# Layer norm statistics of batches 1 to 3 as fp32r passes on high and low halves, with a shared split of u and a new order of calls

**Profiler page.** How to read it: one execution, slowest core, us unless ns; L and a number is a source line. 1 busy time by engine, 2 the same in 40 slices (tenths; PEclk the granted TensorE clock), 3 DMA queues, 4 the chain that set the end, 5 groups by cost and what they waited for, 6 DMA issues and landing times.

```text
span 469.3 us, 6542 instructions
## 1 busy us (share of the span) xinstructions
PE 449.2 (96%) x2486; PEld 408.8 (87%) x2486; DVE 224.3 (48%) x491; ACT 191.2 (41%) x411; POOL 103.1 (22%) x104
## 2 busy tenths in 40 slices
PE   3969989999999999999999999999999999999997
PEld 3948768699998998889999988889999998998996
DVE  2576687877762453457633561465751105621101
ACT  3375686686421741545422342354621115430111
POOL 4023516495200200132500000043520003420000
PEclk9998999999999999999999999999999999999999
DMA  7391111315000000500000000000000000000000
GB/s 223 125 264 46 40 62 47 119 50 143 3 0 1 0 18 0 159 16 2 0 1 1 0 18 0 17 1 17 0 1 17 1 15 1 1 17 0 18 17 15
DMA packets 16356, 17.35 MB, mean 37 GB/s; under 512 B 9727, under 2 KB 13763, under 8 KB 16325
## 3 DMA queue, kind: packets, MB, share of 16 engines
q1 hardware_dynamic: 16325, 16.93, 12.0%
HBM read 14.70 MB, written 2.23 MB: 36 GB/s over the span
## 4 chain that ended last, share of the span: by engine, by line
PE 92%; ACT 3%; DVE 2%; DMA 1%; issue 1%; POOL 1%; SPq 0%; ACTq 0%; POOLq 0%
PE spatial L1545 50%; PE front L1545 21%; PE hidden L1545 21%; DMA early<-kT 1%; DVE turned L1062 0%; ACT early L569 0%; ACT early_next L532 0%; ACT early_next L531 0%; POOL v_lo L377 0%; ACT L670 0%; POOL wq_lo L342 0%; DVE early_next L1064 0%; ACT w_hi L478 0%; DVE h_lo L1198 0%; ACT q_next L514 0%
## 5 line engine op out<-in xcount | busy, mean ns | idle before, releaser
L1545 PE MATMUL spatial<-w_hi,v_hi 128*128 128x352 f32 (+1 forms) x384 | 132.0, 344 | 0.0
L1545 PE MATMUL spatial<-w_hi,v_lo 128*128 128x352 f32 (+1 forms) x384 | 125.6, 327 | 0.0
L1545 PE MATMUL spatial<-w_lo,v_hi 128*128 128x352 f32 (+1 forms) x384 | 125.4, 327 | 0.0
L1545 PEld LDWEIGHTS spatial<-w_hi,v_hi 128*128 128x128 f32 x384 | 72.1, 188 | 3.8 <-POOL v_lo L377 0.2
L1545 PEld LDWEIGHTS spatial<-w_lo,v_hi 128*128 128x128 f32 x384 | 72.3, 188 | 3.4
L1238 DVE TENSOR_TENSOR late<-spatial,late 128x352 f32<-128x352 f32 (+1 forms) x48 | 25.6, 535 | 97.9 <-PE spatial L1545 68.0
L1545 PEld LDWEIGHTS spatial<-w_hi,v_lo 128*128 128x128 f32 x384 | 72.1, 188 | 0.0
L644 ACT ACTIVATE late<-hidden 128x352 f32<-128x352 f32 (+1 forms) x40 | 18.7, 468 | 96.5 <-PE hidden L1545 56.4
L377 POOL TENSOR_TENSOR v_lo<-vn,v_hi 128x512 fp32r<-128x512 f32 x32 | 41.2, 1295 | 53.0 <-ACT v_hi L635 53.0
L365 POOL TENSOR_TENSOR x_lo<-stream,x_hi 128x352 fp32r<-128x352 f32 (+1 forms) x12 | 11.6, 970 | 151.7 <-ACT x_hi L601 104.7
L1198 DVE SCALAR_TENSOR_TENSOR h_lo<-front,h_hi 128x352 fp32r<-128x352 f32 (+1 forms) x48 | 24.9, 526 | 19.1 <-ACT h_hi L588 18.8
(11 more groups left out here) (191 smaller groups left out, 826.4 us busy)
## 6 DMA issues: line engine op xcount, KB each, us to landing
stage<-wT SPq DMA_DIRECT2D x8, 544.0 KB, 3.5
stream<-qT SPq DMA_DIRECT2D x4, 544.0 KB, 6.0
v_sb<-vN SPq DMA_DIRECT2D x8, 256.0 KB, 4.1
early<-kT SPq DMA_DIRECT2D x3, 544.0 KB, 4.5
out<-late SPq DMA_DIRECT2D x8, 176.0 KB, 1.8
ds_sb<-dft_s SPq DMA_DIRECT2D x1, 1164.5 KB
out<-late SPq DMA_DIRECT2D x4, 192.0 KB, 1.9
early_next<-kT SPq DMA_DIRECT2D x1, 544.0 KB, 4.1
```

The costliest lines, as they stand in the source:

```text
L1545: return nc.tensor.matmul(out, lhsT, rhs, start=start, stop=stop)
```

**Starting point.**

| | before |
|---|---|
| median of three runs | 471.38 us (471.19 to 471.49) |
| profiled execution | 471.05 us |
| its span | 469.3 us |
| TensorE (PE) busy | 449.2 us, 96% |
| VectorE (DVE) busy | 224.3 us, 48% |
| ScalarE (ACT) busy | 191.2 us, 41% |
| GpSimd (POOL) busy | 103.1 us, 22% |
| share of PE in the chain that ended last | 92% |
| mean granted TensorE clock | 0.996 |

**Task.**

```python
def _attn_ref(q, k, v, S1, S2):
    q_p, k_p = (phi(q), phi(k))            # products of two 8-feature projections
    kv = np.einsum('bhsf,bhsd->bhfd', k_p, v)
    z = np.sum(k_p, axis=2)
    num = np.einsum('bhsf,bhfd->bhsd', q_p, kv)
    den = np.einsum('bhsf,bhf->bhs', q_p, z)[..., None] + 1e-06
    return (num / den).astype(np.float32)

def _moe_ref(x, w_ch1, w_ch2):
    X = np.fft.fft(x, axis=1)
    X = np.fft.fft(X, axis=2)
    u = x + np.real(X).astype(np.float32)
    mu = np.mean(u, axis=-1, keepdims=True)
    var = np.mean((u - mu) ** 2, axis=-1, keepdims=True)
    un = (u - mu) / np.sqrt(var + 1e-06)
    ch = np.maximum(un @ w_ch1, 0.0) @ w_ch2
    return (u + ch).astype(np.float32)

def _moe2_ref(x, w_in, w_spatial, b_spatial, w_out):
    h = np.maximum(x @ w_in, 0.0)
    u, v = (h[..., :d_ff // 2], h[..., d_ff // 2:])
    v_n = (v - v.mean(-1)) / np.sqrt(v.var(-1) + 1e-06)      # shortened
    v_s = np.einsum('ts,bsd->btd', w_spatial, v_n) + b_spatial[None, :, None]
    return ((u * v_s) @ w_out).astype(np.float32)
```

**Change tried.**

`center_u` and `variance` of batches 1 to 3 become two fp32r passes each, over the high and the low half of u and of the squares; batch 0 keeps fp32 matmuls. The split of u serves both `center_u` and `up`, so it is made once for all three chunks and kept in a buffer of full length, which lies where the keys of the early buffer lay; the load of the next keys waits until the last `up` of the batch is through. ScalarE squares twice, once unrounded and once to the high half, and GpSimd subtracts the two (`sq_rest`). Two tables are rounded at the start (`tables_round`). The order of calls on all engines and of the loads is new. The buffers of the diff that lie in the early buffer take the place of two smaller ones.

```diff
-        avg = sb("avg", [P, P])
-        cen_sb = sb("cen_sb", [P, P])
+        avg_r = sb("avg_r", [P, P], F32R)
+        cen_r = sb("cen_r", [P, P], F32R)
...
-        u_part = [sb(f"u_{x}", [P, CW], F32R) for x in ("hi", "lo")]
+        u_part = [sb(f"u_{x}", [P, S], F32R, over="early", at=4 * S * i) for i, x in enumerate(("hi", "lo"))]
+        sq_part = [sb("sq_hi", [P, CW], F32R), sb("sq_lo", [P, NC, CW], F32R, over="early", at=4 * (3360 - NC * CW))]
...
+        cen_raw, avg_raw = turned[:, 0:P], turned[:, P:2 * P]
...
             def load_k(b):
 
                 if b >= 2:
-                    sp.wait_ge(u_done, 2 if b == 2 else 2 * b)
+                    sp.wait_ge(h1_done, K1 * NC * b)
                 sp.dma_start(early(b).k_sb[:], kT[b]).then_inc(ld_k[b % 2], 16)
...
-                sp.dma_start(cen_sb[:], center).then_inc(ld_cen, 16)
+                sp.dma_start(cen_raw, center).then_inc(ld_cen, 16)
...
+            load_k(0)
             load_wk()
-            load_k(0)
+            load_wq()
             load_q(0)
-            load_wq()
             load_v(0)
-            load_center()
             load_tables()
             load_k(1)
...
-            pool.memset(avg[:], 1.0 / DM).then_inc(setup, 1)
+            pool.memset(avg_raw, 1.0 / DM).then_inc(setup, 1)
...
                 pool.wait_ge(u_rounded, i + 1)
-                pool.tensor_tensor(u_part[1][:, 0:tn], stream(b)[:, t0:t0 + tn], u_part[0][:, 0:tn].bitcast(F32),
+                u = slice(t0, t0 + tn)
+                pool.tensor_tensor(u_part[1][:, u], stream(b)[:, u], u_part[0][:, u].bitcast(F32),
                                    ALU.subtract).then_inc(u_split, 1)
+
+            def sq_rest(b, c):
+
+                i = b * NC + c
+                tn = CHUNKS[c][1]
+                pool.wait_ge(squared, i + 1)
+                pool.tensor_tensor(sq_part[1][:, c, 0:tn], sq[:, c, 0:tn], sq_part[0][:, 0:tn].bitcast(F32),
+                                   ALU.subtract).then_inc(sq_split, 1)
 
...
             w_rest_of(7, 1)
+            w_rest_of(7, 2)
+            x2_rest(0, 1)
+            v_rest(0, 0)
+            u_rest(1, 0)
+            u_rest(1, 1)
+            v_rest(0, 1)
+            sq_rest(1, 0)
+            x2_rest(0, 2)
+            u_rest(1, 2)
+            sq_rest(1, 1)
+            v_rest(0, 2)
...
-                act.activation(sq[:, c, 0:tn], stat_bank(b, c, 0)[:, 0:tn], ACT.Square).then_inc(squared, 1)
+                last = act.activation(sq[:, c, 0:tn], stat_bank(b, c, 0)[:, 0:tn], ACT.Square)
+                if b:
+                    act.wait_ge(var_done, i)
+                    last = act.activation(sq_part[0][:, 0:tn], stat_bank(b, c, 0)[:, 0:tn], ACT.Square)
+                last.then_inc(squared, 1)
+
+            def tables_round():
+
+                act.wait_ge(ld_cen, 32)
+                act.activation(cen_r[:], cen_raw, ACT.Copy)
+                act.wait_ge(setup, 9)
+                act.activation(avg_r[:], avg_raw, ACT.Copy).then_inc(stat_tables, 1)
...
             def u_round(b, c):
 
-                i = b * NC + c
-                t0, tn = CHUNKS[c]
-                act.wait_ge(u_done, 2 * b + (2 if c else 1))
-                if i:
-                    act.wait_ge(h1_done, K1 * i)
-                act.activation(u_part[0][:, 0:tn], stream(b)[:, t0:t0 + tn], ACT.Copy).then_inc(u_rounded, 1)
+                u = slice(CHUNKS[c][0], sum(CHUNKS[c]))
+                act.wait_ge(u_done, 2 * b + 2)
+                if b == 1:
+                    act.wait_ge(h1_done, K1 * NC)
...
+            raw_round(0)
             q_round(0, 0, 0)
+            q_round(0, 0, 1)
             keys(0)
-            raw_round(0)
-            q_round(0, 0, 1)
             q_round(0, 1, 0)
             q_round(0, 1, 1)
...
             def den_invert(b, c):
 
                 dve.wait_ge(den_copied, b * NC + c + 1)
+                if b == 0 and c == 0:
+                    dve.wait_ge(stat_tables, 1)
                 link(invert(early(b).rden[:, c, 0:CHUNKS[c][1]], CHUNKS[c][1]))
...
             def center_w1():
 
                 pe.wait_ge(ld_cen, 32)
-                mm(SP[0][:, :], cen_sb[:], w1_raw, True, True).then_inc(w1_proj, 1)
+                pe.wait_ge(stat_tables, 1)
+                mm(SP[0][:, :], cen_r[:].bitcast(F32), w1_raw, True, True).then_inc(w1_proj, 1)
 
             def center_u(b, c):
 
                 i = b * NC + c
                 t0, tn = CHUNKS[c]
-                if c < 2:
-                    pe.wait_ge(u_done, 2 * b + c + 1)
-                if b == 1 and c < 2:
+                out = stat_bank(b, c, 0)[:, 0:tn]
+                if b == 0:
+                    if c < 2:
+                        pe.wait_ge(u_done, c + 1)
+                else:
+                    pe.wait_ge(u_split, i + 1)
+                if b == 1 and c == 0:
                     pe.wait_ge(h1_split, K1 * NC)
                 if b < 2 and c == 2:
                     pe.wait_ge(squared, NC * b + 1)
                 if b >= 2 and c:
                     pe.wait_ge(squared, i)
-                mm(stat_bank(b, c, 0)[:, 0:tn], cen_sb[:], stream(b)[:, t0:t0 + tn], True, True).then_inc(centered, 1)
+                if b == 0:
+                    last = mm(out, cen_r[:].bitcast(F32), stream(b)[:, t0:t0 + tn], True, True)
+                else:
+                    mm(out, cen_r[:], u_part[0][:, t0:t0 + tn], True, False)
+                    last = mm(out, cen_r[:], u_part[1][:, t0:t0 + tn], False, True)
+                last.then_inc(centered, 1)
 
             def variance(b, c):
 
                 i = b * NC + c
-                t0, tn = CHUNKS[c]
+                tn = CHUNKS[c][1]
+                out = stat_bank(b, c, 1)[:, 0:tn]
                 pe.wait_ge(squared, i + 1)
+                if b:
+                    pe.wait_ge(sq_split, i - NC + 1)
                 if c:
                     pe.wait_ge(std_done, i)
                 elif b == 1:
                     pe.wait_ge(x1_done, NC)
-                mm(stat_bank(b, c, 1)[:, 0:tn], avg[:], sq[:, c, 0:tn], True, True).then_inc(var_done, 1)
+                if b == 0:
+                    last = mm(out, avg_r[:].bitcast(F32), sq[:, c, 0:tn], True, True)
+                else:
+                    mm(out, avg_r[:], sq_part[0][:, 0:tn], True, False)
+                    last = mm(out, avg_r[:], sq_part[1][:, c, 0:tn], False, True)
+                last.then_inc(var_done, 1)
 
...
             def up(b, c, k):
 
                 i = b * NC + c
-                tn = CHUNKS[c][1]
...
-                      [u[:, 0:tn] for u in u_part]).then_inc(h1_done, 1)
+                      [u[:, t0:t0 + tn] for u in u_part]).then_inc(h1_done, 1)
...
+            center_u(1, 1)
+            v_half(0, 4)
+            spatial(0, 0, 0, 0, 1)
+            spatial(0, 0, 3, 0, 1)
             variance(1, 0)
-            center_u(1, 1)
...
```

More of the change, by code:

```diff
@@ L432, in _ @@
             u_rest(2, 0)
+            u_rest(2, 1)
+            u_rest(2, 2)
+            sq_rest(2, 0)
+            sq_rest(2, 1)
+            sq_rest(2, 2)
             v_rest(1, 0)
@@ L691, in _ @@
             num_copy(0, 1)
+            raw_round(1)
+            w1_round()
             den_copy(0, 2)
             num_copy(0, 2)
+            raw_round(2)
+            keys(1)
+            round_w(0)
             q_round(1, 0, 0)
-            keys(1)
             q_round(1, 0, 1)
-            q_round(1, 1, 0)
             dft_copy(0, 0)
-            raw_round(2)
             dft_copy(0, 1)
@@ L726, in _ @@
             hidden(0, 0, 3)
-            query(1, 2, 1)
-            u_round(0, 1)
+            query(1, 2, 0)
+            round_w(4)
             den_copy(1, 1)
-            num_copy(1, 1)
-            round_w(3)
             deviation(0, 1)
-            den_copy(1, 2)
             hidden(0, 1, 0)
             hidden(0, 1, 1)
+            query(1, 2, 1)
+            num_copy(1, 1)
+            x2_round(0, 0)
+            round_w(5)
+            den_copy(1, 2)
+            hidden(0, 1, 2)
+            deviation(0, 2)
             num_copy(1, 2)
-            hidden(0, 1, 2)
-            u_round(0, 2)
             hidden(0, 1, 3)
-            x2_round(0, 0)
+            round_w(6)
+            v_relu_of(0, 0)
+            round_w(7)
             dft_copy(1, 0)
@@ L743, in _ @@
             dft_copy(1, 2)
-            deviation(0, 2)
-            round_w(4)
+            v_std_of(0, 0)
             hidden(0, 2, 0)
+            hidden(0, 2, 1)
+            sines_copy(1, 0)
+            round_w(8)
+            sines_copy(1, 1)
             x2_round(0, 1)
[L748 to L752, removed]
+            round_b()
+            v_relu_of(0, 1)
+            v_relu_of(0, 2)
+            v_round_of(0, 0)
             hidden(0, 2, 2)
             hidden(0, 2, 3)
[L755 to L758, removed]
+            u_round(1, 0)
+            u_round(1, 1)
+            v_std_of(0, 1)
+            v_std_of(0, 2)
+            u_round(1, 2)
```

(272 more changed lines are left out.)

1000 lines of the change are left out of this document (467 added, 533 removed).

**Predicted.** The prediction took TensorE, busy for 96% of the span, to bound the kernel. From 471.4 us it took 5.0 us for the passes and 0.8 us for the start, and added 0.6 us for batch 1: 466.2 us, range 463.4 to 468.8 us.

**Effect.** Run time went down by 1.1%.

| | before | after |
|---|---|---|
| median, first comparison | 471.28 us (471.18 to 471.49, 4 runs) | 465.87 us (464.83 to 467.57, 4 runs) |
| ratio to before, 95% interval | | 0.9887 (0.9871 to 0.9903) |
| median, second comparison, another job | 471.41 us (15 runs) | 466.93 us (465.75 to 467.97, 5 runs) |
| ratio to before, 95% interval | | 0.9896 (0.9881 to 0.9910) |
| profiled execution, its span | 471.05 us, 469.3 us | 467.57 us, 465.8 us |

The change makes the kernel 1.0 to 1.1% faster. The profiled execution is the slowest of the first four of the changed kernel, so its trace stands nearer to the one before than the medians do.

A forecast was written before the change was run, and what follows sets the result against it.

The forecast's parts named there:

- The two smaller terms of the sum: At the start, earlier keys and query tables win 0.8 us; in batch 1, fuller GpSimd and later centering give back 0.6 us.
- The passes: Centering and averaging, batches 1 to 3: 18 fp32 matmuls become pairs of fp32r passes on TensorE, counted as 5.0 us saved.
- The earlier keys and query tables at the start: At the start, keys requested before the small table and query tables loaded and rounded earlier shorten TensorE's waits: 0.8 us won.
- Batch 1 with GpSimd full: In batch 1, three more subtractions on nearly full GpSimd and centering waiting for the split of u: 0.6 us given back.
- The way to the other side: In batch 1, the longer statistics chain is exposed for all three chunks: about 473 us; chance of slower 0.05.

**Why the prediction was right.**

The prediction was 466.2 us with a range of 463.4 to 468.8 us; the changed kernel took 465.87 us, and 466.93 us in a second comparison, against 471.3 to 471.4 us before. The main cause of the gain is the one it named: 18 fp32 matmuls of the layer norm became pairs of fp32r passes on TensorE, which is busy 96% of the span. With these matmuls put back to fp32, and everything else as changed, the kernel took 471.91 us, a ratio to before of 0.9997 where the changed kernel has 0.9887: the passes are worth 5.2 us (4.8 us by the second comparison), give or take 1.1 us. They are worth this in the new order only: in the old one the same passes made the kernel 18 us slower. The two smaller terms of the sum, and a clock that it left out, did not come out as forecast, and all the rest of the change came to nothing together. The total was met in part by luck.

- **The passes, forecast 5.0 us: right in size, wrong in how they were priced.** The sum took the records' durations, 2 x 459 = 918 ns against 2 x 322 = 644 ns. Records overlap: from start to start an fp32 matmul of 352 columns took 0.59 us and a pair of fp32r passes 0.32 us, 0.64 and 0.35 us for 384 columns. Every record of 352 columns is longer than its share of that time by nearly the same amount (459 - 295 = 164 ns for an fp32 record, 322 - 160 = 162 ns for an fp32r pass), and two records stood on both sides, so it fell out of the difference: 274 ns by durations, 0.27 us by starts. 12 x 0.27 + 6 x 0.29 = 5.0 us. Had the number of records changed, the sum would have been wrong. The two records of 511 ns for 384 columns were indeed swollen, as the prediction guarded against: 0.29 us was won there, not 0.35 us. The Trainium skill, page "TensorE: Matmul & The Clock Gate", section "Wait — 56ns, not 53.3ns?", also counts back-to-back matmuls from start to start, in bf16 and at the full clock as N / 2.4 GHz plus about 2.5 ns; by that, an estimate for one pass of 352 columns is 149 ns. The trace has 160 ns for an fp32r pass, and the measurement decides.
- **The earlier keys and query tables at the start, forecast 0.8 us won: seen in the trace, not in the time.** Put alone into the kernel before, they gave a ratio of 0.9998 (0.9989 to 1.0007), though TensorE's first wait was 1.0 us shorter in the trace; why is open. In the changed kernel's trace TensorE is 1.74 us ahead of the kernel before at the second of the attention's three sums (23.96 against 25.70 us), and only 0.28 us at the next queries (38.89 against 39.17 us). Between the two lies its halved clock.
- **Batch 1 with GpSimd full, forecast 0.6 us given back: not found.** Between 92 and 120 us TensorE idled for 0.13 us. The row that carried this term, GpSimd busy for 11.71 of 12 us between 96 and 108 us, described the old order; in the new one it was busy for 7.91 us there. Ahead of that, between 86 and 91 us, TensorE idled for 3.2 us where it had idled for 1.2 us before, but for low halves on VectorE and an activation on ScalarE, not for GpSimd.
- **Not in the prediction at all: the clock.** In the changed kernel TensorE idled 2.06 us and 0.95 us between 25 and 30 us, and 0.97 us and 2.28 us between 86 and 91 us. The granted clock lay at 1.2 GHz for 10.2 us from 28.7 us and for 3.4 us from 90.2 us, against 3.4 us before. With matmuls that nobody reads put into those gaps the kernel took 463.53 us, 2.3 to 2.7 us less (ratio 0.9839). The Trainium skill, page "TensorE: Matmul & The Clock Gate", section "What's actually happening", says that "the default state is throttled, and activity releases the throttle"; the runs agree, since activity alone, without any use, held the clock at 2.4 GHz.
- **Why the sum held all the same.** With the matmuls in fp32, the new order and start gave 0.9997 of the time before, where the forecast had a net gain of 0.2 us for them; with the gaps filled as well they gave 0.9959 (0.9936 to 0.9983), 469.91 us. So the halved clock costs the new order about 2 us, and without it the order would be about 2 us ahead of the kernel before. How much of that lead is the order's own is not shown: the kernel before has 3.4 us at half clock, worth at most 1.7 us, and was not run with its gaps filled.
- **The way to the other side, given 473 us for a longer chain in batch 1 with GpSimd full, was real, too small, and seen in the wrong place.** The same passes in the old order, with the splits placed by hand where they had to be, took 489.54 us (ratio 1.0386). TensorE waited 5.06 us in batch 1, 2.9 us in batch 2 and 3.9 us in batch 3, each time because the rounding of u starts only when VectorE has written all of it; before, centering started on the first half. In batch 1 this costs 2.3 us and the split itself 1.7 us. Behind these waits the clock lay at half, for 27.3 us in all. In the changed kernel u is whole at 88.3 us and centering starts at 93.3 us without a wait: its order puts other work between the two.

**What to carry to other kernels.**

Price a matmul from its start to the next start in the timeline; durations of overlapping records count the same time twice, and their difference came out right here only because the number of records stayed. A cheaper instruction with a longer chain of preparation is worth its saving only where the engine has other work queued meanwhile, so the change and its order must be judged together. When a buffer or a split is shared, look at what its first user now waits for: here it was the whole of u instead of its first half. After every change look at the granted clock around the engine's gaps: here waits of 2.06 and 0.95 us came with 10.2 us at half speed. Filling the gaps with matmuls that nobody reads won 2.3 to 2.7 us, where a first wait shortened by 1.0 us won nothing that could be measured.

**What the runs showed of the hardware.**

- Half the clock around short gaps: the small matmuls of batch 1's keys, 18 in a row, took 4.05 us at 1.2 GHz and 2.23 us at 2.4 GHz. The four gaps of 0.95 to 2.28 us, filled with 22 matmuls of 512 columns, gave a mean clock of 0.999 instead of 0.985.
- Gaps of like length had unlike results: the kernel before idled 2.06 and 2.48 us between 27 and 35 us and lost the clock for 3.4 us, the changed one idled 2.06 and 0.95 us between 25 and 30 us and lost it for 10.2 us. What decides this was not tested.
- At the start of both kernels fp32r passes of 384 columns took 0.32 us from start to start, against 0.17 to 0.18 us later, although the profile's clock reads 1.00 there.
- An fp32r pass of 352 columns took 0.16 us from start to start, and an fp32 matmul 0.59 us, which is 3.7 times as long.
- At a mean clock of 0.999 to 1.000 the order with fp32 matmuls and filled gaps still took 466.4 to 470.0 us, so the clock does not explain all of the spread between runs; the cause of the rest is open.
